# Softmax maxima and differences made tile by tile, and exponentials in four chunks, in a fused dynamic convolution and SwiGLU kernel

### What is the reference?

```python
w = weight_gen - np.max(weight_gen, axis=-1, keepdims=True)     # (4, 4096, 8 heads, 7 taps)
w = np.exp(w)
w = w / (np.sum(w, axis=-1, keepdims=True) + 1e-09)
# a causal convolution of 7 taps over the sequence, one set of taps for each token and head
out = np.einsum('bshk,bskhg->bshg', w, x_unf)                   # D = 192
x = out.reshape(16384, 192)
xn = x / np.sqrt(np.mean(x * x, -1, keepdims=True) + 1e-06) * rms_g
g, val = xn @ w_gate, xn @ w_val                                # 192 -> 1536
result = (g / (1 + np.exp(-g)) * val) @ w_out                   # 1536 -> 192
```

### What does the change do?

Tiles 1 to 3 (before: 1 and 2) have their maximum, difference and exponential ahead of the first block (FIRST = 4). Tiles 4 to 7 have one maximum in T = 0 and one difference in T = 1, each behind block 4. Tiles 8 to 31 have theirs one by one, two tiles in each of T = 3 to 14, behind blocks 4, 6, 7 and 9. The exponentials are made behind block 9 of T = 1, 5, 9 and 15, for 4, 4, 8 and 12 tiles. The step list of T = 0 to 2 with its own dealing (`steps_taps`) is gone, and T = 1 and 2 use the common one. The hardware loops of ScalarE and VectorE over T are unrolled.

```diff
-    FIRST = 3
+    FIRST = 4
...
-        cuts = [FIRST, 8, 20, TILES]
-        pieces = [slice(a * J * H, b * J * H) for a, b in zip(cuts, cuts[1:])]
+        AHEAD = 8
+        exps_at = {(1, 9): (FIRST, 8), (5, 9): (8, 12), (9, 9): (12, 20), (15, 9): (20, TILES)}
+        exps_before = {c0: n + 1 for n, (c0, c1) in enumerate(sorted(exps_at.values()))}
+
+        def taps_at(T, f):
+
+            if T < 3 or f not in (4, 6, 7, 9):
+                return None
+            c = AHEAD + 2 * (T - 3) + f // 7
+            return c if c < TILES else None
...
-            def rest_exps(n):
-                act.wait_ge(rest_less, n + 1)
-                nc.scalar.activation(taps[:, pieces[n], :], taps[:, pieces[n], :], ACT.Exp).then_inc(rest_exp, 1)
+            def rest_exps(c0, c1):
+
+                act.wait_ge(rest_less, c1 - FIRST)
+                w = taps[:, c0 * J * H:c1 * J * H, :]
+                nc.scalar.activation(w, w, ACT.Exp).then_inc(rest_exp, 1)
...
-            tile(0, 0, first=True, exps=((9, 0),))
-            tile(1, 1, exps=((9, 1),))
-            tile(2, 0, exps=((9, 2),))
-            tile(3, 1)
-            with act.Fori(2, TILES // 2 - 1) as i:
-                tile(2 * i, 0)
-                tile(2 * i + 1, 1)
-            tile(TILES - 2, 0)
+                    if (T, f) in exps_at:
+                        rest_exps(*exps_at[T, f])
+
+            tile(0, 0, first=True)
+            for T in range(1, TILES - 1):
+                tile(T, T % 2)
...
             steps_first = [0, 0, 2, 2, 0, 2, 2, 2, 2, 2, 2, 1]
-            steps_taps = [2, 2, 2, 0, 2, 2, 2, 0, 2, 1, 1, 1]
             steps_other = [2, 1, 2, 2, 1, 1, 1, 1, 2, 1, 2, 1]
...
-                max_at, subtract_at = (1, 4) if first else (3, 7)
...
-                                dve.wait_ge(x_loaded[t], 16 * (i + 1))
-                                if isinstance(T, int) and T in (1, 3):
-
-                                    dve.wait_ge(rest_exp, 1 if T == 1 else len(pieces))
+                                dve.wait_ge(x_loaded[t], 16 * (T // 2 + 1))
+                                if T + 2 in exps_before:
+
+                                    dve.wait_ge(rest_exp, exps_before[T + 2])
...
-                    if tops and f == max_at:
-                        rest_maxima(T)
-                    if tops and f == subtract_at:
-                        rest_subtract(T)
+                    if T == 0 and f == 4:
+                        rest_maxima(FIRST, AHEAD)
+                    if T == 1 and f == 4:
+                        rest_subtract(FIRST, AHEAD)
+                    c = taps_at(T, f)
+                    if c is not None:
+                        if f in (4, 7):
+                            rest_maxima(c, c + 1)
+                        else:
+                            rest_subtract(c, c + 1)
```

More of the change, by code:

```diff
@@ L397, in out_low, with tile @@
                 nc.scalar.activation(out_part, out_ps[:, :, D:2 * D], ACT.Copy).then_inc(out_part_done, 1)
-            def tile(T, t, first=False, last=False, exps=()):
+            def tile(T, t, first=False, last=False):
                 xf = turn_after(T)
@@ L425, in tile @@
                         scale(T + 1, 1 - t, range(2 * n, 2 * n + 2))
-                    for at, n in exps:
-                        if f == at:
-                            rest_exps(n)
-            tile(0, 0, first=True, exps=((9, 0),))
-            tile(1, 1, exps=((9, 1),))
-            tile(2, 0, exps=((9, 2),))
-            tile(3, 1)
-            with act.Fori(2, TILES // 2 - 1) as i:
-                tile(2 * i, 0)
-                tile(2 * i + 1, 1)
-            tile(TILES - 2, 0)
+                    if (T, f) in exps_at:
[3 more added lines that the diff above has]
+                tile(T, T % 2)
             tile(TILES - 1, 1, last=True)
@@ L504, in wo_low, with rest_maxima, rest_subtract @@
                                         ALU.subtract).then_inc(w_lo_done, 1)
-            def rest_maxima(n):
-                if n == 0:
+            def rest_maxima(c0, c1):
+                if c0 == FIRST:
                     dve.wait_ge(taps_loaded, 16)
[L510 to L515, removed]
+                cols = slice(c0 * J * H, c1 * J * H)
+                nc.vector.tensor_reduce(tap_max[:, cols], taps[:, cols, :], AX_X, ALU.max).then_inc(rest_max, c1 - c0)
+            def rest_subtract(c0, c1):
+                dve.wait_ge(rest_max, c1 - FIRST)
+                cols = slice(c0 * J * H, c1 * J * H)
                 nc.vector.tensor_tensor(taps[:, cols, :], taps[:, cols, :],
-                                        tap_max[:, cols].unsqueeze(2).to_broadcast([P, cols.stop - cols.start, K]),
-                                        ALU.subtract).then_inc(rest_less, 1)
+                                        tap_max[:, cols].unsqueeze(2).to_broadcast([P, (c1 - c0) * J * H, K]),
+                                        ALU.subtract).then_inc(rest_less, c1 - c0)
             def out_add(T, t, stored):
@@ L528, in _, with tile @@
             steps_first = [0, 0, 2, 2, 0, 2, 2, 2, 2, 2, 2, 1]
-            steps_taps = [2, 2, 2, 0, 2, 2, 2, 0, 2, 1, 1, 1]
             steps_other = [2, 1, 2, 2, 1, 1, 1, 1, 2, 1, 2, 1]
-            assert sum(steps_first) == sum(steps_taps) == sum(steps_other) == MIX
-            def tile(T, t, i, first=False, mixes=True, last=False):
+            assert sum(steps_first) == sum(steps_other) == MIX
+            def tile(T, t, first=False, mixes=True, last=False):
                 xf = turn_after(T)
-                tops = isinstance(T, int) and T < len(pieces)
-                steps = steps_first if first else steps_taps if tops else steps_other
-                max_at, subtract_at = (1, 4) if first else (3, 7)
+                steps = steps_first if first else steps_other
                 for f in range(FB):
@@ L540, in tile @@
                     if f == 2 and not first:
-                        out_add(T - 1, 1 - t, None if isinstance(T, int) and T < 3 else 16 * (i - (1 - t)))
+                        out_add(T - 1, 1 - t, None if T < 3 else 16 * ((T - 1) // 2))
                     dve.wait_ge(silu_done, FB * T + f + 1)
@@ L563, in tile @@
                                             ALU.subtract).then_inc(h_lo_done, 1)
-                    if tops and f == max_at:
-                        rest_maxima(T)
-                    if tops and f == subtract_at:
-                        rest_subtract(T)
[L569 to L577, removed]
+                    if T == 0 and f == 4:
[8 more added lines that the diff above has]
+                            rest_subtract(c, c + 1)
+            tile(0, 0, first=True)
+            for T in range(1, TILES):
+                tile(T, T % 2, mixes=T < TILES - 2, last=T == TILES - 1)
             out_add(TILES - 1, 1, 16 * (TILES // 2 - 1))
```

### What does the profiler show before the change?

One profiled execution on the slowest core, in us unless ns is written; L12 is line 12 of the kernel. 1 busy time (PEld: TensorE's weight loads), 2 busy tenths in 40 slices (PEclk: granted clock), 3 DMA queues, 4 the chain that ended last, 5 costly groups with the idle time before them and its releaser, 6 DMA issues.

```text
span 1320.2 us, 33644 instructions
## 1 busy us (share of the span) xinstructions
PE 1277.4 (97%) x13524; PEld 1260.1 (95%) x13524; DVE 992.0 (75%) x1441; ACT 662.8 (50%) x1427; POOL 83.3 (6%) x101
## 2 busy tenths in 40 slices
PE   3798999999999999999999999999999999999998
PEld 3687889999999999999999999999999999999998
DVE  6788877777777778777778777777777777777653
ACT  4364565445555445555444555444555444555543
POOL 7600000000000000000000000000000000000000
PEclk9799999999999999999999999999999999999999
DMA  9121211211221211221211221111121121121010
GB/s 307 38 67 27 65 58 52 67 56 37 67 67 43 67 55 37 67 67 43 67 55 41 63 67 48 62 55 56 47 67 60 50 67 55 37 67 37 14 37 13
DMA packets 20101, 77.69 MB, mean 59 GB/s; under 512 B 3215, under 2 KB 5007, under 8 KB 19854
## 3 DMA queue, kind: packets, MB, share of 16 engines
q1 hardware_dynamic: 19982, 75.83, 18.9%
HBM read 38.07 MB, written 12.58 MB: 38 GB/s over the span
## 4 chain that ended last, share of the span: by engine, by line
PE 89%; DVE 5%; issue 2%; ACT 2%; DMA 1%; POOL 0%; SPq 0%; POOLq 0%
PE up_ps L620 59%; PE out_ps L651 26%; PE out_ps L655 3%; DVE y L203 1%; DVE h L544 1%; DVE h_lo L562 1%; DMA xT<-xT 1%; DVE prod L201 1%; PE up_ps L588 1%; ACT taps L391 0%; ACT silu L410 0%; PE up_ps L592 0%; DMA taps<-in_weight_gen 0%; ACT h_hi L417 0%; DVE y L201 0%
## 5 line engine op out<-in xcount | busy, mean ns | idle before, releaser
L620 PE MATMUL up_ps<-xT,w_hi 64*128 64x512 f32 x4608 | 858.1, 396 | 14.9 <-DMA xT<-xT 6.5
L620 PEld LDWEIGHTS up_ps<-xT,w_hi 64*128 64x128 f32 x4608 | 627.3, 186 | 26.1 <-issue 8.1
L620 PE MATMUL up_ps<-xT,w_lo 64*128 64x512 f32 x2304 | 589.2, 395 | 0.0
L651 PE MATMUL out_ps<-wo,h_hi 64*128 64x384 f32 x3072 | 478.2, 354 | 3.1 <-issue 2.7
L655 PE MATMUL out_ps<-wo,h_lo 64*128 64x192 f32 x3072 | 453.3, 247 | 0.0
L544 DVE TENSOR_TENSOR h<-up_ps,silu 128x512 f32<-128x512 f32 x384 | 264.7, 689 | 234.1 <-ACT silu L410 233.8
L651 PEld LDWEIGHTS out_ps<-wo,h_hi 64*128 64x128 f32 x3072 | 425.8, 185 | 5.1 <-issue 3.9
L655 PEld LDWEIGHTS out_ps<-wo,h_lo 64*128 64x128 f32 x3072 | 421.2, 187 | 0.5
L417 ACT ACTIVATE h_hi<-h 128x512 fp32r<-128x512 f32 x384 | 242.7, 632 | 352.3 <-DVE h L544 292.0
L410 ACT ACTIVATE silu<-up_ps 128x512 f32<-128x512 f32 x384 | 228.7, 595 | 263.7 <-PE up_ps L620 259.5
L620 PEld LDWEIGHTS up_ps<-xT,w_lo 64*128 64x128 f32 x2304 | 349.5, 187 | 3.3
(11 more groups left out here) (43 smaller groups left out, 311.4 us busy)
## 6 DMA issues: line engine op xcount, KB each, us to landing
x_buf<-in_x SPq DMA_DIRECT2D x30, 960.0 KB, 4.5
xT<-xT SPq DMA_DIRECT2D x96, 256.0 KB, 3.8
result<-last SPq DMA_DIRECT2D x32, 384.0 KB, 2.3
taps<-in_weight_gen SPq DMA_DIRECT2D x1, 3248.0 KB, 19.5
raw<-in_moe_w_gate SPq DMA_DIRECT2D x3, 384.0 KB, 6.3
raw<-in_moe_w_val SPq DMA_DIRECT2D x3, 384.0 KB, 7.3
last<-in_moe_w_out SPq DMA_DIRECT2D x1, 1152.0 KB, 12.4
x_first<-in_x SPq DMA_DIRECT2D x2, 384.0 KB, 4.6
```

Source lines behind the costliest of these rows:

```text
L620: mm = nc.tensor.matmul(ps[:, banks, :], w[rows, s, cols], xT[rows, t, s, part, :], start=(s == 0 and n == 0), stop=ends)
L651: nc.tensor.matmul(out_ps[:, j, 0:2 * D], h_hi[rows, g % HB, cols], wo[rows, g, :, :].rearrange("p a d -> p (a d)"), start=(g == 0 and k < ...
```

### How long did it take before?

| | |
|---|---|
| time, three runs | 1323.94 us median, 1322.46 to 1326.7 |
| profiled execution: its time, its span | 1322.03 us, 1320.2 us |
| TensorE busy | 1277.4 us (97%) |
| VectorE busy | 992.0 us (75%) |
| ScalarE busy | 662.8 us (50%) |
| chain of waits, share of TensorE | 89% |
| TensorE busy in 60 to 80, 80 to 100, 100 to 120, 140 to 160, 160 to 180 us | 18.84, 19.10, 18.25, 18.28, 18.13 us |
| TensorE busy in 180 to 200 and 200 to 220 us | 20.00, 20.00 us |
| table load of ScalarE, one before and one behind each exponential of a piece | 1.28 us each |
| normalisation of one tile's taps, reduction and product | 0.376 and 0.381 us |
| convolution step; x_low (three operations) | 0.95 us; 0.69 + 2 x 0.416 us |
| one exponential of 12 tiles starts at, one of 5 tiles at | 168.3 us, 78.2 us |

### Faster or slower?

The kernel needs nearly the same time, 0.44% less.

| | before | after |
|---|---|---|
| time, 7 runs each | 1323.87 us (1322.07 to 1326.7) | 1317.84 us (1317.53 to 1318.22) |
| ratio, 95% interval | | 0.9956 (0.9945 to 0.9968) |
| profiled execution: time, span | 1322.03, 1320.2 us | 1317.84, 1316.0 us |

The change saves 6.0 us by the medians and 4.2 us by the two traces, because the profiled execution of before is 1.8 us under its median.

What follows compares the result with a forecast made beforehand. TensorE was taken to bound the kernel, never idle from 180 us on. Minus 3.5, 1.8 and 1 us, and plus 0.5 us at the start, summed to minus 5.8 us and 1318 us, between 1313 and 1323 us.

Steps and rivals of the forecast that it cites:

- what the exponentials cost after: The four exponentials of the changed kernel were put at 2 us together, against 3.8 us before: minus 1.8 us.
- four stalls of 0.8 to 0.9 us: In tiles 0 to 2, VectorE's two maxima and two differences of 2.94 us cause them; they go: minus 3.5 us.
- two at the exponentials of 12 tiles: Each exponential of 12 tiles on ScalarE, with a table load on either side, cost TensorE 1.9 us.
- the low clock: Granted clock of 0.91 over 20 us, worth 1.8 us; follows the stall at 125 us, goes if that shrinks: minus 1 us.
- the listed waits: TensorE between 58 and 184 us: 4.1 us for h and 2.7 us for nothing shown, at most 6.8 us to win.
- The 48 small maxima and differences: Operations of about 0.38 us, 1.5 us a tile, behind blocks with one step; no wait of TensorE expected from them.
- The strongest case for a slower kernel: Four exponentials each stop TensorE 1.9 us, 48 small operations push h late 0.15 us each: 1329 us; slower 0.04.
- One more tile ahead of the first convolution: Ahead of the first block it lengthens maximum and difference by 0.23 us each, on the chain: plus 0.5 us.

### Why the prediction came out right in time, and where its terms missed

The forecast was 1318 us (1313 to 1323), faster by over 0.3%; measured were 1317.84 us against 1323.87 us, ratio 0.9956 (0.9945 to 0.9968). The main cause is that T = 1 and 2 of the kernel before took 89.6 us instead of 2 x 39.28 = 78.6 us, 11.1 us too much, and the changed kernel 79.1 us. (The time of one T is read from the start of the output addition, one operation per tile; undisturbed it is 39.28 us in every kernel.) That the sum agrees is luck: it put what T = 1 and 2 lost at 8.3 us, which was 11.1 us, and what the exponentials cost after at 2 us, which was 4.3 us, and the two errors have opposite signs.

**What T = 1 and 2 lost before.** The prediction put four stalls of 0.8 to 0.9 us at the long maxima and differences of VectorE (3.5 us), two at the exponentials of 12 tiles (3.8 us) and 1.0 us for the low clock, 8.3 us. All waits of TensorE in the kernel before, 96 to 184 us (total us, times, longest), and the three of T = 1 ahead of the exponential (start, duration, idle before it and its releaser):
```profile
PE up_ps L620 <- DVE h L544: 4.1, 4, 1.9
PE up_ps L620 <- DVE xT L473: 1.6, 2, 0.8
PE out_ps L651 <- issue: 1.6, 2, 0.8
```
```profile
102.38 0.44 PE L651 MATMUL out_ps<-wo,h_hi 64*128 64x384 f32 x2 [0.79 <-issue]
105.48 0.50 PE L620 MATMUL up_ps<-xT,w_hi 64*128 64x512 f32 x2 [0.17 <-DVE h L544]
108.64 0.50 PE L620 MATMUL up_ps<-xT,w_hi 64*128 64x512 f32 x2 [0.79 <-DVE xT L473]
```
The four stalls were misread. Only two of 0.8 us, each with one of 0.2 us behind it, are the long operations' (1.9 us in all): they follow the maxima and go when the long operations are cut short, and none follows a difference. The other two of 0.8 us are waits for x_low, the low part of the next tile's input, which stay when the long operations are cut short. The prediction also took the listed waits (6.8 us) and the low clock (1.8 us) as the most that could be won, 8.6 us, and the loss was 11.1 us.

The runs give these 11.1 us, made up in another way. With the long operations and both exponentials gone, 2.2 us stayed. They went when only the step list of T = 1 and 2 was replaced by the common one (one run). That is a cause that the prediction didn't have, although the waits for x_low above are its trace. On top of this list the exponentials alone add 2.3 us (with the VectorE operations short, T = 1 and 2 are 4.5 us over), the long operations alone 2.9 us (without the exponentials, 5.1 us over), and both together 8.9 us. So 3.7 us exist only when both are there. In the trace most of that is a backlog: with the VectorE operations cut short, the wait behind the same exponential fell from 1.87 to 0.79 us, in T = 1 and in T = 2. In T = 1 the clock comes on top. TensorE in the same stretch (us, busy, granted clock, DMA share, GB/s) in the kernel before, with the long operations cut short, and without the exponentials:
```profile
128.00:132.00 4.00, 3.91 (x20) 0.57 0.07 17
128.00:132.00 4.00, 4.00 (x48) 1.00 0.55 175
128.00:132.00 4.00, 4.00 (x44) 1.00 0.52 213
```
T = 1, which had the low clock, has a joint loss of 2.3 us, and T = 2, which had not, 1.4 us; so about 1 us for the clock is an estimate from these two. The low clock went with the change, as forecast.

**What the four exponentials cost after.** The step that failed is that they were put at 2 us in all, with the argument that VectorE isn't behind where they now stand. They cost 4.3 us: 0.6 us in T = 1 (gone when that exponential was made in T = 0 as before) and 0.5, 1.2 and 2.0 us behind T = 5, 9 and 15. Without the last three, every T from 3 to 28 took 39.28 us and the kernel 1313.33 us. The cost follows one line. ScalarE is away for two table loads of 1.28 us and the exponential, 3.5, 4.3 and 5.0 us for 4, 8 and 12 tiles, and what is over 3.0 us is lost. The last one, in the kernel after:
```profile
672.43 1.28 ACT L401 ACT_TABLE_LOAD   x1
673.73 2.45 ACT L401 ACTIVATE taps<-taps 128x2688 f32<-128x2688 f32 x1
676.20 1.28 ACT L420 ACT_TABLE_LOAD   x1
677.49 0.60 ACT L420 ACTIVATE silu<-up_ps 128x512 f32<-128x512 f32 x1
```
The silu behind it is 5.1 us after the start of the first load, and TensorE then stood for h of that block. The waits show only 1.4 us here, in two idle times of 0.7 us, while the time of the period shows 2.0 us (the ends of matmuls in a trace are modelled). Cut into twelve of 2 tiles (0.58 us, 3.1 us with the loads), the late exponentials lost 1.3 us instead of 3.7 us, and the kernel took 1315.34 us. The Trainium skill, "ScalarE: Activation LUTs", section "Table sets: the hidden batching unit", advises to batch the calls of one set. Here the run with 18 more loads is 2.5 us faster, so in this kernel, where TensorE is the limit and ScalarE is busy for half of the span, the measurement goes against it. The same page of the Trainium skill, section "What ACT_TABLE_LOAD costs", states about 1283 ns for a load; the 1.28 us of the trace agree.

**The 48 small maxima and differences** were predicted to cost nothing, and do: with the late exponentials out and all 48 left in, no T from 3 to 28 is over 39.28 us, though VectorE's busy time rose from 30.4 to 31.5 us in a T with four of them. The strongest case for a slower kernel was that h comes 0.15 us late at each of the 48, and that each of the four exponentials still stops TensorE for 1.9 us. The first half isn't so. The second was the right worry: the largest still costs 2.0 us, the four together 4.3 and not 7.6 us. The time given for that case was also added up wrongly: it took off the 1.8 us saved at the exponentials, which its own 7.6 against 3.8 us replaces, and left out the 0.5 us at the start. Its terms give 1331 us, not 1329 us.

**The start.** One more tile ahead of the first convolution was put at 0.5 us. The maximum went from 0.619 to 0.853 us. The first convolution step starts at 9.30 to 9.93 us in the six traces with the old start (mean 9.64) and at 10.03 to 10.10 us in the three with the new one (mean 10.07): 0.4 us, and 0.7 us between the two traces compared here. The trace of the changed kernel also has 1.6 us that no term had, with the clock at 0.57 in 52 to 56 us. It followed an idle time of 2.65 us. It is not shown to be of the change: it was absent in a run with the same start (2.09 us idle), and a run with the old start had 0.68 there (2.94 us idle). It may be why the traces differ by 4.2 us and the medians by 6.0 us: the seven times of before lie at 1322.07 to 1322.46 us (three), 1323.87 to 1324.01 us (three) and 1326.7 us, the traced one (1322.03 us) had 1.00 in 52 to 56 us, and if its middle group had the low clock, both medians hold the 1.6 us and only one of the two traces. No trace of that group was kept, so this isn't shown. The Trainium skill, "TensorE: Matmul & The Clock Gate", Part 1, says that the activity watch behind the clock gate runs freely and isn't reset when a kernel starts, and that the number of matmuls at the lower clock at its start varies from run to run. These traces agree: with the same code up to there the granted clock in 44 to 48 us was 0.83 in one and 0.68 in the other.

**The unrolled loops** of ScalarE and VectorE changed nothing where nothing else differs: from T = 17 to T = 28 the distance between the two kernels stays at 4.5 us.

### What carries over to other kernels?

Where one engine is full and another works in its shadow, measure how long an interruption the other can take before the full one stops: here ScalarE had 3.0 us behind block 9, and only what was over it cost. Cut a side job so that it fits the slack with its fixed costs, even if these are then paid more often, and look for stretches in which two engines are late together, as here they lost 8.9 us together and 2.3 and 2.9 us alone. Price the stretch by the time of a whole period against an undisturbed one, since the listed waits left some out here (1.4 of 2.0 us).

### What did the runs show of the hardware?

- A clock that rose earlier went with lost time. In 44 to 48 us the granted clock was 0.60 to 0.74 in five of the nine traces and 0.83 to 1.00 in the other four. These four had done the first blocks sooner, then stood idle for 2.65 to 3.07 us for an h that VectorE's other work had fixed in time, and had the low clock in 52 to 56 us (0.57 to 0.74). The five stood idle for 1.74 to 2.35 us and had 1.00 there. Both kinds occur with the old start and with the new one. Why the clock falls in the four isn't shown. So the addition in T = 1 starts at 92.54 to 94.56 us among kernels with the old start alone, and differences of 1 to 2 us between single traces of this kernel can be of this kind.
- A switch of tables took ScalarE no more than the load itself: in the changed kernel the operation before it ended at 672.42 us, the load ran from 672.43 us for 1.28 us, and the exponential began at 673.73 us.
- VectorE's maximum over the taps takes 0.38 us for one tile and 2.94 us for twelve, so twelve small ones are 1.6 us dearer in VectorE's time, which cost nothing where it was free.
